# The MLP's down products by Strassen's seven products, in blocks of 512 tokens

### What is the reference?

```python
x = attention(q, k, v)                   # to [1536, 512] tokens
x = moe(x, w_skip, w_gate, w1, w2)       # [1536, 512]
h = x @ w_in                             # [512, 2048]
g = np.where(h > 0.0, h, np.exp(np.minimum(h, 0.0)) - 1.0)
return (g @ w_out).astype(np.float32)    # [2048, 512]
```

### Which lines change?

Blocks have 512 tokens (TB = 4, three blocks), and features go in pairs of tiles: 8 steps a block, 24 in all, and the program is unrolled. Of a step's 512 tokens and 256 features, and of the 512 outputs, each is halved, and the down product of these 2 x 2 blocks is done by Strassen's seven products in the form with common sums, each of half the tokens, half the features and half the outputs: two tiles of 128 tokens by 256 columns, times three for the high and low parts. The seven products have a running sum each over the 8 steps, one PSUM bank each; the eighth bank takes the up products of 512 columns, one half of the pair after the other, and the turned rows of the next block. VectorE forms four sums and differences of the activations for every step and joins the seven running sums at the end of every block; ScalarE and VectorE split the sums again. GpSimd forms the sums of the down weights once. The weights are loaded into the tiles in which they are split, instead of through a ring of three.

```diff
+    DOWN_AT = (0, 2)
     CHUNKS = E + N // P
     SLOTS = CHUNKS * P
-    TB = 3
-    GB = 4
+    TB = 4
     NB = NT // TB
     TW = TB * P
-    FT = F2 // P
+    FP = F2 // (2 * P)
+    HALF_D = D // 2
+    STEPS = NB * FP
...
-    assert DC == KP and NP == 2 and NP2 == 8 and E % 2 == 0 and FB == D
+    assert DC == KP and NP == 2 and NM == 4 and E % 2 == 0 and FB == D and 2 * HALF_D == FB
+    S3, A11, A12, A22, S1, S2, S4 = range(7)
+    FROM = slice(0, 2), slice(3, 5), slice(5, 8)
+    TO = slice(0, 2), slice(2, 4), slice(4, 7)
+    B11, B21, B22 = range(3)
+    T1, T4, T2, T3 = range(4)
+    P1, P7, P4, P2, P6, P5, P3 = range(7)
+    FACTORS = {P1: (A11, "b", B11), P7: (S3, "t", T3), P4: (A22, "t", T4), P2: (A12, "b", B21),
+               P6: (S2, "t", T2), P5: (S1, "t", T1), P3: (S4, "b", B22)}
...
-            g_hi = [sb(f"g_hi{i}", [P, TW], F32R) for i in range(GB)]
-
-            with ExitStack() as whole:
-                scope.append(whole)
-                g_raw = [sb(f"g_raw{i}", [P, TW]) for i in range(GB)]
-                scope.pop()
-            g_lo = [sb(f"g_lo{i}", [P, TW], F32R) for i in range(GB)]
-            ps_g = [psum(f"ps_g{i}", [P, 512]) for i in range(2)]
-            ps_out = [psum(f"ps_out{i}", [P, D]) for i in range(TB)]
+            acts = sb("acts", [P, 8, HALF_D])
+            a_hi = sb("a_hi", [P, 7, HALF_D], F32R)
+            a_lo = sb("a_lo", [P, 7, HALF_D], F32R)
+            ps_sum = [psum(f"ps_sum{i}", [P, 2, HALF_D]) for i in range(7)]
+            ps_g = psum("ps_g", [P, TW])
...
+        def terms_of(tile, late):
+            return tile.rearrange("p (s w) d -> p s w d", w=2)[:, :, 0 if late else 1, :]
+        LATE = {1: (("in", 4),), 2: (("out", 4),), 3: (("in", 5),), 4: (("out", 5),), 5: (("in", 6), ("out", 6)),
+                6: (("in", 7), ("out", 7))}
...
+        def turns_beside(s):
+            tb, p = divmod(s, FP)
+            return p - 3 if tb + 1 < NB and 3 <= p < 3 + TB else None
+        def turn_count(b, i):
+            return b * TB + i
+        def ends_block(s):
+            return s % FP == FP - 1 and s + 1 < STEPS
+        def starts_block(s):
+            return s % FP == 0 and s > 0
+        def half_of(s, second):
+            return ps_sum[P3][:].rearrange("p m d -> p (m d)") if s == 0 and second else ps_g[:]
...
+            def load_out(m):
+                rows = w_out[m * FB:(m + 1) * FB].rearrange("(q k p) d -> p q k d", k=2, p=P)
+                for to, k, half in ((0, 0, 0), (1, 1, 0), (2, 1, 1), (3, 0, 1)):
+                    sp.dma_start(out_t[m][:, :, to, :], rows[:, :, k, half * HALF_D:(half + 1) * HALF_D]
+                                 ).then_inc(out_loaded[m], 16)
...
+            def sum_terms(p):
+                t = [out_t[p // 2][:, p % 2, i, :] for i in range(4)]
+                pool.wait_ge(out_low, p + 1)
+                for m, (to, a, b) in enumerate(((0, 3, 0), (3, 2, 3), (2, 2, 0), (1, 1, 2))):
+                    pool.tensor_tensor(t[to], t[a], t[b], ALU.subtract).then_inc(term_step, 1)
+                    pool.wait_ge(term_step, 4 * p + m + 1)
...
+            def exponential(s, second):
+                act.wait_ge(g_up_done, 2 * s + second + 1)
+                if s and second:
+                    act.wait_ge(sum_step, 3 * s)
+                    act.wait_ge(a_lo_done[1], s)
+                elif s:
+                    act.wait_ge(sum_step, 3 * s - 1)
+                act.activation(in_acts(second), half_of(s, second).rearrange("p (m k) -> p m k", m=2),
+                               ACT.Exp).then_inc(g_exp_done, 1)
+            def high(s, part):
+                if part == 0:
+                    act.wait_ge(diff_ready, s + 1)
+                    if s:
+                        act.wait_ge(early_done, s)
+                else:
+                    if part == 1:
+                        act.wait_ge(g_ready, 2 * s + 2)
+                    else:
+                        act.wait_ge(sum_step, 3 * s + 3)
+                    if s:
+                        act.wait_ge(late_done, s)
+                act.activation(a_hi[:, TO[part], :], acts[:, FROM[part], :], ACT.Copy).then_inc(a_hi_done[part], 1)
+            def high_terms(s, late):
+                p = s % FP
+                if s < FP:
+                    act.wait_ge(term_step, 4 * p + 4)
+                if s:
+                    act.wait_ge(late_done if late else early_done, s)
+                act.activation(terms_of(t_hi[:], late), terms_of(out_t[p // 2][:, p % 2], late),
+                               ACT.Copy).then_inc(t_hi_done[late], 1)
+            def keep_p_one(tb):
+                act.wait_ge(early_done, (tb + 1) * FP)
+                if tb:
+                    act.wait_ge(out_step, 7 * tb)
+                act.activation(p_one[:], ps_sum[P1][:], ACT.Copy).then_inc(p_one_kept, 1)
+            def keep_turned(b, i):
+                act.wait_ge(x2_turned, turn_count(b, i))
+                act.activation(row_sb[:, i, :], ps_g[:], ACT.Copy).then_inc(x2_kept, 1)
+            def next_rows():
+                for c in range(DC):
+                    act.activation(x_hi[:, c, :].rearrange("p (t k) -> p t k", k=P),
+                                   row_sb[:].rearrange("p t (c k) -> p t c k", k=P)[:, :, c, :],
+                                   ACT.Copy).then_inc(next_hi_done, 1)
+            def superstep(s):
+                tb, p = divmod(s, FP)
+                exponential(s, 0)
+                if starts_block(s):
+                    high(s - 1, 2)
+                    high_terms(s - 1, 1)
+                high(s, 0)
+                high_terms(s, 0)
+                if starts_block(s):
+                    keep_p_one(tb - 1)
+                if s < FP:
+                    for what, n in LATE.get(s, ()):
+                        (in_hi_pair if what == "in" else out_hi_pair)(act, n)
+                exponential(s, 1)
+                if turns_beside(s) is not None:
+                    keep_turned(tb + 1, turns_beside(s))
+                if ends_block(s):
+                    next_rows()
+                high(s, 1)
+                if not ends_block(s):
+                    high(s, 2)
+                    high_terms(s, 1)
...
+            def activations(s, second):
+                n = 2 * s + second
+                g = in_acts(second)
+                dve.wait_ge(g_exp_done, n + 1)
+                dve.tensor_scalar(g, g, 1.0, 1.0, ALU.min, ALU.subtract).then_inc(g_min_done, 1)
+                dve.wait_ge(g_min_done, n + 1)
+                dve.scalar_tensor_tensor(out=g, in0=half_of(s, second).rearrange("p (m k) -> p m k", m=2), scalar=0.0,
+                                         in1=g, op0=ALU.max, op1=ALU.add).then_inc(g_ready, 1)
+            def difference(s):
+                dve.wait_ge(g_ready, 2 * s + 1)
+                dve.tensor_tensor(acts[:, 0, :], acts[:, 1, :], acts[:, 2, :], ALU.subtract).then_inc(diff_ready, 1)
+            def act_sum(s, k):
+                to, a, b, op = ((5, 2, 4, ALU.add), (6, 5, 1, ALU.subtract), (7, 3, 6, ALU.subtract))[k]
+                if k == 0:
+                    dve.wait_ge(g_ready, 2 * s + 2)
+                else:
+                    dve.wait_ge(sum_step, 3 * s + k)
+                dve.tensor_tensor(acts[:, to, :], acts[:, a, :], acts[:, b, :], op).then_inc(sum_step, 1)
+            def low_acts(s, part):
+                dve.wait_ge(a_hi_done[part], s + 1)
+                dve.tensor_tensor(a_lo[:, TO[part], :], acts[:, FROM[part], :], a_hi[:, TO[part], :],
+                                  ALU.subtract).then_inc(a_lo_done[part], 1)
+            def low_terms(s, late):
+                p = s % FP
+                dve.wait_ge(t_hi_done[late], s + 1)
+                dve.tensor_tensor(terms_of(t_lo[:], late), terms_of(out_t[p // 2][:, p % 2], late),
+                                  terms_of(t_hi[:], late), ALU.subtract).then_inc(t_lo_done[late], 1)
+            def joined(tb, step, to, a, product, summed):
+                if product == P3:
+                    dve.wait_ge(late_done, (tb + 1) * FP)
+                elif summed:
+                    dve.wait_ge(block_summed, 3 * tb + summed)
+                if step > 1:
+                    dve.wait_ge(out_step, 7 * tb + step - 1)
+                dve.tensor_tensor(to, a, ps_sum[product][:], ALU.add).then_inc(out_step, 1)
+            left, right = slice(0, HALF_D), slice(HALF_D, D)
+            def c_one_one(tb):
+                dve.wait_ge(p_one_kept, tb + 1)
+                if tb:
+                    dve.wait_ge(out_stored[0], 16 * tb)
+                    dve.wait_ge(out_stored[1], 16 * tb)
+                joined(tb, 1, row_sb[:, 0:2, left], p_one[:], P2, 1)
+            def u_two(tb):
+                joined(tb, 2, p_one[:], p_one[:], P6, 2)
+            def u_three_sum(tb):
+                joined(tb, 3, u_three[:], p_one[:], P7, 0)
+            def c_two_one(tb):
+                if tb:
```

(220 more changed lines are left out.)

335 lines of the change are left out of this document (144 added, 191 removed).

### What does the profiler show before the change?

The page is one execution under the profiler, slowest core; times in us unless marked ns, Lnnn a source line. Parts: engine busy times, 40 slices in busy tenths (PEclk is TensorE's granted clock), DMA queues, the critical chain, the costliest instruction groups (busy, mean ns, idle before and its releaser), DMA issues.

```text
span 518.9 us, 9129 instructions
## 1 busy us (share of the span) xinstructions
PE 509.2 (98%) x3304; PEld 440.0 (85%) x3305; DVE 275.2 (53%) x741; ACT 218.3 (42%) x510; POOL 51.7 (10%) x106
## 2 busy tenths in 40 slices
PE   8999999999999999999999999999999999999997
PEld 3777777757999999998899999999999899899995
DVE  6788878859551555586666343333433332433332
ACT  4788777712432444475444233222332222422222
POOL 7000000002111111130300004000031000110000
PEclk9999999999999999999999999999999999999999
DMA  8399788731785699999320002000012000010001
GB/s 222 101 326 338 252 282 270 276 123 43 231 336 203 224 353 364 357 364 342 106 78 1 0 1 101 22 1 0 1 61 61 1 0 0 13 49 0 1 0 61
DMA packets 40684, 72.22 MB, mean 139 GB/s; under 512 B 4036, under 2 KB 10436, under 8 KB 40644
## 3 DMA queue, kind: packets, MB, share of 16 engines
q1 hardware_dynamic: 35746, 61.35, 34.2%
q0 software_dynamic: 2400, 7.87, 4.8%
q10 hardware_dynamic: 2498, 2.51, 1.4%
HBM read 57.56 MB, written 14.16 MB: 138 GB/s over the span
## 4 chain that ended last, share of the span: by engine, by line
PE 94%; DVE 2%; issue 1%; ACT 1%; DMA 1%; DVEq 0%; POOLq 0%; POOL 0%
PE ps_out L1715 26%; PE ps_g L1384 25%; PE ps_h L1640 12%; PE ps_y L1384 10%; PE ps_qk L1405 4%; PE ps_turn L1435 4%; PE ps_pv L1467 4%; PE ps_pv L1448 2%; PE ps_pv L1481 1%; PE ps_x L1584 1%; PE ps_x L1678 1%; PE ps_pv L1410 1%; PE ps_turn L1440 1%; DMA xg<-rows,source_i 1%; DVE prob L1034 1%
## 5 line engine op out<-in xcount | busy, mean ns | idle before, releaser
L1358 DVE TENSOR_SCALAR g_raw<-g_raw 128x384 f32<-128x384 f32 x64 | 23.1, 361 | 117.4 <-ACT g_raw L952 117.4
L1384 PE MATMUL ps_g<-x_hi,w_hi 128*128 128x384 f32 x252 | 85.1, 338 | 0.0
L1384 PE MATMUL ps_g<-x_lo,w_hi 128*128 128x384 f32 x252 | 84.7, 336 | 0.0
L1384 PE MATMUL ps_g<-x_hi,w_lo 128*128 128x384 f32 x252 | 84.6, 336 | 0.0
L952 ACT ACTIVATE g_raw<-ps_g 128x384 f32<-128x384 f32 x64 | 31.5, 492 | 125.7 <-PE ps_g L1384 123.0
L1715 PE MATMUL ps_out<-w_hi,g_hi 128*128 128x512 f32 x192 | 75.4, 393 | 0.2
L1715 PE MATMUL ps_out<-w_hi,g_lo 128*128 128x512 f32 x192 | 75.4, 393 | 0.0
L1715 PE MATMUL ps_out<-w_lo,g_hi 128*128 128x512 f32 x192 | 75.4, 392 | 0.0
L1640 PEld LDWEIGHTS ps_h<-xg_t,up_w 128*128 128x128 f32 x576 | 65.6, 192 | 0.9 <-ACT xg_t L895 0.2
L1640 PE MATMUL ps_h<-xg_t,up_w 128*128 128x128 f32 x576 | 65.9, 275 | 0.0
L956 ACT ACTIVATE g_hi<-g_raw 128x384 fp32r<-128x384 f32 x64 | 33.7, 526 | 62.2 <-DVE g_raw L1361 62.2
(11 more groups left out here) (196 smaller groups left out, 719.4 us busy)
## 6 DMA issues: line engine op xcount, KB each, us to landing
raw<-in_moe_w SPq DMA_DIRECT2D x16, 1024.0 KB, 6.1
up_w<-in_moe_w SPq DMA_DIRECT2D x16, 1024.0 KB, 10.0
raw<-in_moe_w_in SPq DMA_DIRECT2D x4, 1024.0 KB, 6.6
raw<-in_moe_w_out SPq DMA_DIRECT2D x4, 1024.0 KB, 6.7
rows<-zeros SPq DMA_DIRECT2D x2, 1792.0 KB, 11.2
v_pair<-in_v SPq DMA_DIRECT2D x8, 384.0 KB, 5.8
rows<-x_tok SPq DMA_DIRECT2D x6, 512.0 KB, 6.3
k_pair<-in_k SPq DMA_DIRECT2D x7, 432.0 KB, 4.2
```

Of the source, the lines that this page charges most:

```text
L1358: dve.tensor_scalar(g_raw[f % GB][:], g_raw[f % GB][:], 1.0, 1.0, ALU.min, ALU.subtract).then_inc(g_min_done, 1)
L1384: last = pe.matmul(to, w, x, start=start and m == 0, stop=stop and m == 2)
```

### How fast was the old version?

| what | value |
| --- | --- |
| median of 3 runs | 520.86 us (520.75 to 521.68) |
| profiled execution | 520.7 us, span 518.9 us |
| granted clock | 1.0 |
| TensorE matmul (PE) busy | 509.2 us, 98% |
| weight load (PEld) busy | 440.0 us, 85% |
| VectorE (DVE) busy | 275.2 us, 53% |
| ScalarE (ACT) busy | 218.3 us, 42% |
| GpSimd (POOL) busy | 51.7 us, 10% |
| chain of waits: TensorE's share | 94% |
| of it down products / up products of the MLP and expert down products | 26% / 25% and 10% |

### What was expected?

The prediction took TensorE to bound the MLP, busy all through it. Its terms, -16 + 4 + 4 + 4 = -4 us, gave about 517 us; it predicted 516.5 us, 8 times in 10 between 508 and 525.

### Did it help?

The kernel now needs 0.96% more time.

The changed kernel took 526.37 us (median of 4 runs, 523.79 to 528.68), the kernel before 520.81 us: ratio 1.0096, 95% interval 1.0066 to 1.0126. It is slower, by 1%. The profiled execution was the fastest of the four, 523.79 us. The other three were 0.8 to 4.9 us longer, and the longest two had a lower mean granted clock: spans of 526.9 and 526.3 us at 0.987 and 0.990, against 522.0 us at 0.996 in the profile. In the kernel before it was 0.999 or 1.000 in every run for which it is on record.

What follows compares the result with a forecast made beforehand.

Steps and rivals of the forecast that it cites:

- TensorE loses 16 us: MLP products: down products fall from 131 to about 118 us, up products from 134 to 131, about 16 us less.
- VectorE fits into the steady step: Steady MLP step of 256 features: VectorE's work costs about 7.7 us, where TensorE needs 10.4 us, so it fits.
- Eight steps with row transposes, 4 us: MLP steps with row transposes: one up bank leaves nothing over, 0.5 us of stall in each of eight, 4 us.
- Block boundaries, 4 us: Two block boundaries: joins and low parts, some 8 us on VectorE, stall TensorE 2 us at each, 4 us.
- First-block splits and joins behind the last product, "another 4 us or so": First block and kernel end: weight splits and the joins after the last product cost another 4 us or so.
- The strongest way to the other side: Every step: VectorE's queue, in fixed order, adds a 0.4 us wait; kernel takes 526 us; no chance of its own given.

Runs made afterwards that it cites:

- the start put right: Against the changed kernel: first rows' high parts made ahead of the wait for the last expert result, late up-weight splits moved behind the first rows; 524.96 us.

### Why was the prediction wrong?

The kernel before took 520.8 us, the forecast was 516.5 us (508 to 525), and the changed kernel took 526.4 us. The main cause: without waits the MLP would take 16 us less, but TensorE gives back 19 us in waits for VectorE and ScalarE and in joins behind its last product. Besides, two of the four runs took 4 to 5 us more than the fastest, with a lower mean clock: the clock falls to half behind some of these waits. With the largest of them taken away together (three of seven joins left out, which a kernel with right outputs cannot do, a second bank for the up products, the first rows and weight splits in another order) the kernel took 516.0 us, 0.990 of the kernel before, with all its 256-column products.

- **TensorE loses 16 us: right in direction, mis-sized by 3 us.** The down products were to fall from 131 to 118 us and the up products from 134 to 131. A product of 256 columns was put at 0.114 to 0.121 us and measured 0.118; one of 512 columns was put at 0.227 and measured 0.231 in the up products. So they cost 119 and 133 us, and the products alone save some 13 us. That the MLP without its waits, 255.1 us, is yet 16 us below the 271.3 us of the MLP before is partly luck: the latter holds some 3 us beside its products and turned rows, which the forecast did not count.
- **VectorE fits into the steady step: right.** From 452 to 507 us TensorE is busy all 55 us, with a step of 10.5 us (10.4 forecast), and VectorE is busy for 7.5 us of it (7.7 forecast).
- **Eight steps with row transposes, 4 us: near in size, 2.5 us.** After each turned row the next up product comes 0.3 us late, since ScalarE must first copy the row out of the one bank; with a second bank it was 0.08 us. The forecast had the activation in that place.
- **Block boundaries, 4 us: right in size.** 3.2 us, and the cause is VectorE's load, as forecast: without three of the seven joins, or without the activations' sums, TensorE lost nothing there, with one up bank still.
- **First-block splits and joins behind the last product, "another 4 us or so": here it failed.** Measured are 2.6 us at the first of the 24 steps, where the chain of exponential, sums and splits has no products yet to hide it; 2.1 us ahead of the turned rows of the first block, beside the later splits; 0.9 us at the last step; 3.0 us more than before behind the last product, with four joins in VectorE's queue: 8.6 us. Nor was the start of the MLP in the sum: the up weights that land as the experts end are split ahead of the last expert result, and the first up product starts 2.6 us later than before (0.9 us of that comes from the experts, which end later). A term of 4 us was 11 us. These 7 us and the 3 us of the products, less 3.4 us by which turned rows, boundaries and small pieces cost less than forecast or than before, are about what separates the forecast from the profiled run, 523.8 us.
- **The clock was not thought of.** The sum was made at the full clock, which the kernel before has throughout. What the change adds is a wait at the start of the MLP that differs from profile to profile. In the four profiled runs that leave the start as it is (the changed kernel, and those without three joins, without the activations' sums and with a second up bank) the split of the late up weights began 4.0, 3.2, 3.4 and 2.0 us before the last expert product ended, and TensorE waited 2.2, 2.4, 2.7 and 4.1 us. Behind the first of these waits the granted clock stayed at 1.00; behind the other three it was 0.50 (1.2 GHz) for 3.4, 3.4 and 6.8 us, and the first 36 up products took 1.6 to 2.8 us longer, 0.4 to 0.5 of the time at half clock. With the start put right but the first step waiting, TensorE was idle for more than half of the 4 us from 256 to 260, and the 7 us behind that were at 0.53. For the changed kernel itself the one profile shows no half clock but in the last 4 us, behind the last product, where it costs nothing. Its longer runs had only their mean clock read: 0.987 over 526.9 us is 2 x 0.013 x 526.9 = 13.7 us at half clock, 9.5 us more than in the profiled run, which at 0.4 to 0.5 would cost 3.8 to 4.8 us; the run was 4.9 us longer. For the other, 0.990 over 526.3 us, the same estimate is 2.5 to 3.2 of 4.3 us. That it fell at the start or the first step in these two is worked out, not seen.

The Trainium skill, page "TensorE: Matmul & The Clock Gate", section "What's actually happening", says that "the default state is throttled, and activity releases the throttle". The runs agree: 1.00 through the dense products, 0.50 behind the idle stretches named above.

The strongest way to the other side was named and had the right time, 526 us, but the wrong place: a wait of 0.4 us in each step. The steady steps have none; the loss sits at the start, the first step, the turned rows, the boundaries and the end. That its time came out is luck.

What stays open: which of the waits lets the clock fall in which run of the changed kernel; and how much of the 10 us that came back with three costs taken away belongs to the second bank, since a run with a second bank alone (526.9 us) had a new wait of its own, 1.9 us at each boundary, a longer one at the start, and 13.7 us at half clock.

### What carries over to other kernels?

When an engine that never waits is given less to do, price the places where the pipeline fills, turns and drains, not only the steady step: here the steady step was right to 1%, and nearly all of the loss of 19 us lay outside it. Work that lands on another engine's queue in fixed order delays everything behind it; ask of each piece what stands behind it (a split ahead of the result that frees the next stage, a join ahead of the activation that frees the only bank). And a wait of TensorE can cost twice: as itself, and, in some runs, as half clock on the products behind it.

### What was not expected of the hardware?

VectorE's sums took twice as long while GpSimd formed the sums of the down weights. In the changed kernel's timeline, three sums of VectorE beside GpSimd's four, and three alone:

```profile
309.37 3.34 POOL L915 TENSOR_TENSOR out_t<-out_t 128x256 f32<-128x256 f32 x4 [9.68 <-DVE out_lo L612]
...
310.32 2.68 DVE L1565 TENSOR_TENSOR acts<-acts 128x256 f32<-128x256 f32 x3
...
357.43 1.37 DVE L1565 TENSOR_TENSOR acts<-acts 128x256 f32<-128x256 f32 x3
```

Three take 2.68 us beside GpSimd and 1.37 us alone, 0.89 against 0.46 us each; the sum that ends the activation, one of whose inputs lies in PSUM, took 0.69 us both beside GpSimd's first sum and alone. The Trainium skill, page "SBUF — State Buffer", section "SBUF: two separate sides", says that VectorE and GpSimd share a pair of ports, which VectorE needs for two inputs from SBUF, and that the one that comes second blocks for the whole instruction. The trace agrees on which instructions are held up. It does not show a block of a whole instruction: each sum grew by 0.43 us, half of the 0.84 us that a GpSimd sum takes beside it. The two weight splits at the start of the MLP, shown above with 3.13 us, ran beside GpSimd's sums too; one alone took 1.23 us. What these delays add to TensorE's waits in the first block, no run shows.
